# Pairs of heads as the layout of q, k and v, the k'v products between output tiles, and gate columns scaled by POOL

**Profiler page.** One profiled execution on the slowest core, in us unless ns is written; L12 is line 12 of the kernel. 1 busy time (PEld: TensorE's weight loads), 2 busy tenths in 40 slices (PEclk: granted clock), 3 DMA queues, 4 the chain that ended last, 5 costly groups with the idle time before them and its releaser, 6 DMA issues.

```text
span 559.9 us, 10201 instructions
## 1 busy us (share of the span) xinstructions
PE 526.5 (94%) x3900; PEld 472.8 (84%) x3901; DVE 334.7 (60%) x760; ACT 286.0 (51%) x633; POOL 165.4 (30%) x165
## 2 busy tenths in 40 slices
PE   7699888999999999999979999999999999999993
PEld 7687678899999999999867879898887979798982
DVE  0015999778688688788685666356362736556420
ACT  1019863377577577668531565355343635455421
POOL 6002561541633633643503103130401313030101
PEclk9799999899999999999999999999999999999997
DMA  8996332696766775851013994644646164410000
GB/s 260 393 410 261 140 150 65 207 391 240 256 226 220 243 251 202 297 202 41 33 13 97 400 331 124 239 154 170 209 130 230 56 227 155 169 55 29 14 20 15
DMA packets 46869, 102.50 MB, mean 183 GB/s; under 512 B 11579, under 2 KB 11579, under 8 KB 46816
## 3 DMA queue, kind: packets, MB, share of 16 engines
q1 hardware_dynamic: 39328, 86.24, 43.2%
q0 software_dynamic: 5600, 15.48, 8.5%
q10 hardware_dynamic: 1888, 0.07, 0.2%
HBM read 89.77 MB, written 13.59 MB: 185 GB/s over the span
## 4 chain that ended last, share of the span: by engine, by line
PE 80%; DVE 8%; DMA 5%; issue 3%; ACT 1%; POOL 1%; SPq 0%; DVEq 0%; POOLq 0%
PE bank L1311 10%; PE bank L1329 7%; PE bank L1377 6%; PE bank L1378 6%; PE bank L1379 6%; PE bank L1315 6%; PE bank L1316 6%; PE bank L1317 6%; PE bank L1292 5%; PE bank L1313 4%; PE bank L1346 3%; PE bank L1331 3%; PE bank L1195 3%; DMA vin<-in_v 3%; DMA rows<-x_dram,rows_of 3%
## 5 line engine op out<-in xcount | busy, mean ns | idle before, releaser
L1068 DVE TENSOR_TENSOR w2l<-w2raw,w2h 128x512 fp32r<-128x512 f32 x128 | 88.3, 690 | 31.1 <-ACT w2h L702 29.5
L1311 PE MATMUL bank<-xt,w1h 128*128 128x384 f32 (+5 forms) x320 | 88.9, 358 | 0.0
L1313 PE MATMUL bank<-xt,w1l 128*128 128x192 f32 (+5 forms) x320 | 78.5, 245 | 0.0
L702 ACT CAST w2h<-w2raw 128x512 fp32r<-128x512 f32 x128 | 78.1, 613 | 0.0
L560 POOL DMA_INDIRECT out_rows<-yrow,rows_of x23 | 24.5, 1067 | 178.4 <-ACT yrow L765 178.4
L1315 PE MATMUL bank<-xt,w1h 128*128 128x384 f32 (+6 forms) x224 | 69.3, 309 | 1.2 <-issue 1.2
L1329 PE MATMUL bank<-hx,w2h 128*128 128x384 f32 (+5 forms) x256 | 69.3, 353 | 0.1
L1316 PE MATMUL bank<-xt,w1h 128*128 128x384 f32 (+6 forms) x224 | 69.2, 309 | 0.0
L1317 PE MATMUL bank<-xt,w1l 128*128 128x384 f32 (+6 forms) x224 | 69.1, 308 | 0.0
L688 ACT CAST w1h<-w1raw 128x1024 fp32r<-128x1024 f32 x64 | 64.8, 1053 | 0.0
L529 POOL TENSOR_TENSOR w1l<-w1raw,w1h 128x1024 fp32r<-128x1024 f32 x16 | 38.9, 2452 | 83.5 <-ACT w1h L688 83.5
(11 more groups left out here) (179 smaller groups left out, 960.3 us busy)
## 6 DMA issues: line engine op xcount, KB each, us to landing
w1raw<-in_moe_w SPq DMA_DIRECT2D x16, 2048.0 KB, 9.0
w2raw<-in_moe_w SPq DMA_DIRECT2D x16, 2048.0 KB, 9.7
x_dram<-xa SPq DMA_DIRECT2D x6, 792.0 KB, 3.3
qin<-in_q SPq DMA_DIRECT2D x4, 1152.0 KB, 14.6
kin<-in_k SPq DMA_DIRECT2D x3, 1152.0 KB, 17.9
vin<-in_v SPq DMA_DIRECT2D x3, 1152.0 KB, 18.6
kin<-in_k SPq DMA_DIRECT2D x2, 576.0 KB, 5.7
vin<-in_v SPq DMA_DIRECT2D x2, 576.0 KB, 6.8
```

Source lines behind the costliest of these rows:

```text
L702: A.copy(w2h[:, f, :], w2raw[g % 2][:, f, :]).then_inc(w2_hi, 1)
L1068: V.tensor_tensor(w2l[:, f, :], w2raw[g % 2][:, f, :], w2h[:, f, :].bitcast(F32), ALU.subtract)\
L1311: T.matmul(hidden[:, 0:2 * n].rearrange("p (s n) -> p s n", s=2), w1h[:, c, cols], xt[:, :, c, 0:n], start=(c == 0), stop=False)
L1313: last = T.matmul(ps, w1l[:, c, cols], xth[:, c, 0:n], start=False, stop=(c == KC - 1))
```

**Old kernel.**

| what | value |
|---|---|
| median of 3 runs | 564.97 us (563.59 to 566.34) |
| the profiled execution's own time | 561.58 us |
| its span in the profile | 559.9 us |
| PE / DVE / ACT / POOL busy, of the span | 94% / 60% / 51% / 30% |
| chain that ended last: PE / DVE / DMA / issue | 80% / 8% / 5% / 3% |
| hardware DMA queue q1 | 86.24 MB, 43.2% |

**Computes.**

```python
q, k, v: (4, 8, 576, 64)                       # batch, heads, tokens, head_dim
kv  = einsum('bhsd,bhse->bhde', k, v)          # 64 x 64 for each head
o   = einsum('bhsd,bhde->bhse', q, kv)
x   = o / sqrt(mean(o * o, -1) + 1e-6) * g_norm   # rows of 8 * 64 = 512
# layer 1: rows with x @ w_skip > 0 go to expert argmax(x @ w_gate) of 8
# gate_w: the softmax's value at that expert
out[r] = x[r] + gate_w * relu(x[r] @ w1[e]) @ w2[e]
# layer 2: every row to one of 8 experts by out @ w_gate2, at most 576 rows each, without x[r] +
```

**Patch.** The host lays out q, k and v anew inside kernel() by pairs of heads: q arrives turned, so the copies and turnings of q are gone, and k and v arrive so that a product contracts 128 tokens (four such products and one of 64 for each head, where there were nine of 64). Batches 0 and 1 are multiplied ahead of the first tile; batches 2 and 3 have their products behind tiles 2 and 5, their turning behind tiles 3 and 6, their gate columns behind tiles 4 and 7, and banks of their own. The loads go in the order k and v of batches 0 and 1, q of both, k and v of 2 and 3, the other q. ScalarE copies the raw gate columns out of PSUM, and POOL, instead of VectorE, scales them. Warming products stand between batches 0 and 1 and behind most tiles.

```diff
-        kv_ps = [bank[0:2], bank[2:4]]
-        kvt_ps, mg_ps = bank[4:6], [bank[6 + u][:, 0:PAIRS * GC] for u in range(2)]
+
+        kv_ps = [bank[0:2], bank[2:4], [bank[4]] * 2, [bank[5]] * 2]
+        kvt_ps, mg_ps = [bank[4], bank[5], bank[5], bank[4]], [bank[n][:, 0:PAIRS * GC] for n in (6, 7, 4, 5)]
...
+        MADE, TURNED, GATED = (2, J - 4), (3, J - 3), (4, J - 2)
+
+        FIRST = J // 3
...
-                    rows = t[b].rearrange("h s d -> (h s d)").rearrange("(m p x) -> p m x", m=PAIRS, p=P)
-                    sp.dma_start(tile[:, pairs, :], rows[:, pairs, :]).then_inc(landed, 16)
+                    sp.dma_start(tile[:, pairs, :], t[b][:, pairs, :]).then_inc(landed, 16)
 
             def load_q(u):
-                for a in range(2):
-                    sp.dma_start(qin[u][a::2, :, :], q[2 * u + a].rearrange("h (p j) d -> p h (j d)", j=J))\
-                        .then_inc(q_in[u], 16)
+                for n, tiles in enumerate((slice(0, FIRST), slice(FIRST, J))):
+                    sp.dma_start(qin[u][:, tiles, :, :], q[u][:, tiles, :, :]).then_inc(q_in[u][n], 16)
...
+            load_kv(1, slice(0, PAIRS), kv_in[1])
+            load_q(0)
+            for b in range(2, NB):
                 load_kv(b, slice(0, PAIRS), kv_in[b])
-            for u in range(2):
-                load_q(u)
+            load_q(1)
...
-            pool.wait_ge(kv_done, 1)
-            G.memset(kvx[3][:], 0.0).then_inc(cleared, 1)
             pool.wait_ge(params, 16 * 6)
             for t in range(NT):
                 pool.wait_ge(normed, t + 1)
+                pool.wait_ge(graw_sb, t + 1)
+                inv = rstd[:, t, :].rearrange("p (m a) -> p m a", a=2).unsqueeze(3)
+                G.tensor_tensor(glt[:, t, :, :].rearrange("p (m a) c -> p m a c", a=2),
+                                graw[t % 2][:].rearrange("p m (a c) -> p m a c", a=2),
+                                inv.to_broadcast([P, PAIRS, 2, GH]), ALU.mult).then_inc(glt_sb, 1)
...
-            def query_rows(t):
-                u, j = divmod(t, J)
-                if j == 0:
-                    act.wait_ge(q_in[u], 32)
-                if t >= 3:
-                    act.wait_ge(qt_done, t - 2)
-                elif t == 2:
-                    act.wait_ge(mg_done, NB)
-                A.copy(qr[t % 3][:], qin[u][:, :, j * HD:(j + 1) * HD]).then_inc(qr_sb, 1)
-
-            def queries(t):
-                act.wait_ge(qt_done, t + 1)
-                if t >= 3:
-                    act.wait_ge(o_done, t - 2)
-                A.copy(qt[t % 3][:], qt_ps[t % 2].rearrange("p (m c) -> p m c", m=PAIRS)).then_inc(qt_sb, 1)
...
+            def gate_sums(t):
+                if t >= 2:
+                    act.wait_ge(glt_sb, t - 1)
+                A.copy(graw[t % 2][:], o_ps[t % 3][:, :, P:KVW]).then_inc(graw_sb, 1)
...
-            for b in range(NB):
+            for b in range(2):
                 kv_low(b)
                 kv_turned(b)
-            query_rows(0)
-            query_rows(1)
-            queries(0)
-            query_rows(2)
-            queries(1)
-            query_rows(3)
             for t in range(NT):
                 squares(t)
-                if t + 2 < NT:
-                    queries(t + 2)
-                if t + 4 < NT:
-                    query_rows(t + 4)
+                gate_sums(t)
+                if t in MADE:
+                    kv_low(MADE.index(t) + 2)
+                if t in TURNED:
+                    kv_turned(TURNED.index(t) + 2)
                 roots(t)
...
-                V.tensor_tensor(
-                    glt[:, t, :, :].rearrange("p (m a) c -> p m a c", a=2),
-                    o_ps[t % 3][:, :, P:KVW].rearrange("p m (a c) -> p m a c", a=2),
-                    inv.to_broadcast([P, PAIRS, 2, GH]), ALU.mult).then_inc(o_free, 1)
...
+            for b in range(2):
                 kv_high(b)
                 gate_columns(b)
             for t in range(NT):
                 sums(t)
+                if t in MADE:
+                    kv_high(MADE.index(t) + 2)
+                if t in GATED:
+                    gate_columns(GATED.index(t) + 2)
...
+                full = J // 2
                 for m in pairs:
-                    for j in range(J):
+                    for c in range(full + 1):
                         for a in range(2):
                             half = slice(a * HD, (a + 1) * HD)
-                            last = T.matmul(kv_ps[b % 2][a][half, m * HD:(m + 1) * HD],
-                                            kin[b][half, m, j * HD:(j + 1) * HD],
-                                            vin[b][half, m, j * HD:(j + 1) * HD], start=(j == 0), stop=(j == J - 1))
+                            tokens, j = (slice(0, P), a * full + c) if c < full else (half, J - 1)
+                            last = T.matmul(kv_ps[b][a][half, m * HD:(m + 1) * HD],
+                                            kin[b][tokens, m, j * HD:(j + 1) * HD],
+                                            vin[b][tokens, m, j * HD:(j + 1) * HD], start=(c == 0), stop=(c == full))
                 if pairs[-1] == PAIRS - 1:
                     last.then_inc(kv_done, 1)
 
             def turn_kv(b):
                 pe.wait_ge(kvx_sb, 2 * (b + 1))
+                if b == 3:
+                    pe.wait_ge(mg_sb, b)
                 for m in range(PAIRS):
-                    last = T.transpose(kvt_ps[b % 2][:, m * P:(m + 1) * P], kvx[b][:, m, 0:P], ident[:])
+                    last = T.transpose(kvt_ps[b][:, m * P:(m + 1) * P], kvx[b][:, m, 0:P], ident[:])
                 last.then_inc(kvt_done, 1)
 
             def gate_columns(b):
                 pe.wait_ge(kvt_sb, b + 1)
                 if b == 0:
                     pe.wait_ge(gw_sb, 2)
-                if b >= 2:
-                    pe.wait_ge(mg_sb, b - 1)
                 for m in range(PAIRS):
-                    last = T.matmul(mg_ps[b % 2][:, m * GC:(m + 1) * GC], kvt[:, m * P:(m + 1) * P], gw[:, m, :],
+                    last = T.matmul(mg_ps[b][:, m * GC:(m + 1) * GC], kvt[:, m * P:(m + 1) * P], gw[:, m, :],
                                     start=True, stop=True)
                 last.then_inc(mg_done, 1)
 
-            def queries(t):
-                pe.wait_ge(qr_sb, t + 1)
-                if t >= 2:
-                    pe.wait_ge(qt_sb, t - 1)
-                for m in range(PAIRS):
-                    last = T.transpose(qt_ps[t % 2][:, m * P:(m + 1) * P],
-                                       qr[t % 3][:, 2 * m:2 * m + 2, :].rearrange("p h d -> p (h d)"), ident[:])
-                last.then_inc(qt_done, 1)
-
             def outputs(t):
-                u = t // J
-                pe.wait_ge(qt_sb, t + 1)
-                if t == 0:
-                    pe.wait_ge(mg_sb, 2)
-                if t == 2:
-                    pe.wait_ge(mg_sb, NB)
+                u, j = divmod(t, J)
+                if j == 0:
+                    pe.wait_ge(mg_sb, 2 * (u + 1))
+                    pe.wait_ge(q_in[u][0], 16)
+                elif j == FIRST:
+                    pe.wait_ge(q_in[u][1], 16)
                 if t >= 3:
-                    pe.wait_ge(o_free, t - 2)
+                    pe.wait_ge(normed, t - 2)
+                    pe.wait_ge(graw_sb, t - 2)
                 for m in range(PAIRS):
                     for a in range(2):
-                        last = T.matmul(o_ps[t % 3][a * HALF:(a + 1) * HALF, m, 0:KVW], qt[t % 3][:, m, a::2],
+                        last = T.matmul(o_ps[t % 3][a * HALF:(a + 1) * HALF, m, 0:KVW], qin[u][:, j, m, a * HALF:(a + 1) * HALF],
                                         kvx[2 * u + a][:, m, :], start=True, stop=True)
                 last.then_inc(o_done, 1)
 
             low, high_pairs = range(0, PAIRS // 2), range(PAIRS // 2, PAIRS)
             pe.wait_ge(consts, 2)
-            keep_warm(qt_ps[0], 20)
+            keep_warm(bank[4], 20)
             keys_values(0, low)
             keys_values(0, high_pairs)
-            for b in range(NB):
-                if b + 1 < NB:
-                    keys_values(b + 1, low)
-                turn_kv(b)
-                if b + 1 < NB:
-                    keys_values(b + 1, high_pairs)
-                gate_columns(b)
-            queries(0)
-            queries(1)
+            turn_kv(0)
+            gate_columns(0)
+            keep_warm(bank[5], 24)
+            keys_values(1, range(PAIRS))
+            turn_kv(1)
+            gate_columns(1)
             for t in range(NT):
                 outputs(t)
-                if t + 2 < NT:
-                    queries(t + 2)
-            keep_warm(qt_ps[0], 30)
+                for b in range(2, NB):
+                    if t == MADE[b - 2]:
+                        keys_values(b, range(PAIRS))
+                    if t == TURNED[b - 2]:
+                        turn_kv(b)
+                    if t == GATED[b - 2]:
+                        gate_columns(b)
```

(88 more changed lines are left out.)

**Effect.** Slower: a run takes 2.6% more time than it did.

The kernel after takes 579.95 us, median of 4 runs (576.24 to 582.49), against 565.65 us before (4 runs, 563.59 to 573.26). The ratio is 1.026, 95% interval 1.0184 to 1.0336: slower by 1.8 to 3.4%.

What follows compares the result with a forecast made beforehand. Up to 86 us a line of phases bounds the kernel. Tile 0 at 28 us, 41 us of TensorE and 3 us start routing at 72 us, or 65 with overlap; taking 68 saves 18 us: 547 us, range 540 to 555.

Steps and rivals of the forecast that it cites:

- the front wait for batch 1's v: Front, before the first output tile: the chain waits for batch 1's v until 19.3 us.
- batches 2 and 3 off the front: Front: tile 0 needs only batches 0 and 1, so it starts at about 28 us, 17 us earlier.
- 2 or 3 us of delay by 24 warming products: Front: 48 instructions, 0.17 us each at the start, stand ahead of batch 1's products and may delay them.
- the loop of the 18 output tiles: Output tiles: about 41 us of TensorE, then 3 us to the last sum; routing starts at 65 to 72 us.
- TensorE did come to be full: Output loop: TensorE may now pace it, with outputs of 1.33 us and warming products of 0.7 to 1.0 us.
- A batch's 80 instructions: k'v products on TensorE: a batch falls from 144 instructions to 80, so about 2.8 us.
- VectorE's work down: Output loop: VectorE's 1.93 us a tile loses 0.29 us of gate-column scaling, to about 1.65 us plus small waits.
- everything behind it is unchanged: From the routing on: starts 18 us earlier, is otherwise unchanged and stays bound by TensorE.

**Why the prediction was wrong.**

The forecast was 547 us (540 to 555), with a chance of 0.95 of being faster than before; it became 579.95 us against 565.65.

**The main cause: six small parameter loads landed late, because the new layout made the big loads' packets large.** The forecast had the front wait for batch 1's v, since the chain of the kernel before named only that (landed at 19.3 us). It left out that VectorE, in its order, copies batch 0's k'v behind the gate weights, and that these wait for the parameters, which had landed at 16.4 us: a wait hidden 3 us under the one that the chain showed. Nor did it ask what the layout does to packets. The big loads' mean packet went from 2.3 to 6.4 KB, and the last parameter went from 16.4 to 31.4 us. Two runs show the cause. With the same layout padded so that packets are small again, the parameters landed at 16.5 us, the first output tile started at 35.28 us instead of 50.85, and the kernel took 559.89 us. With large packets kept, but the loads behind batch 0 held until the parameters had landed (11.0 us), it took 554.43 us, 0.9838 of the kernel before (0.9784 to 0.9892). That second run holds the rest of the change fixed, and it is some 25 us shorter than 579.95 us; 21.3 us of that is the start of the first output tile, at 29.55 us instead of 50.85.

The Trainium skill, page "DMA: Bandwidth & Descriptors", section "Queues, rings and completion order", says that a DMA engine goes round the queues with work and switches only after a whole packet. The traces agree: the same 1888 small packets took about 15 us to land among packets of 2.3 KB, and 23 to 34 us in four profiles among packets of 6.4 to 7.1 KB.

**Half right: batches 2 and 3 off the front.** The forecast put the first tile at 28 us: 19.3 us for batch 1's v, 6 us for batch 1, and 2 or 3 us of delay by 24 warming products. With the big loads held for the parameters it started at 29.55 us, against 45.09 us before. That it came so near is partly luck: the chain of that run has no wait for v, but batch 0's turning and gate columns and the warming products one after another up to 22.19 us, and it took parameters at 11.0 us; with small packets, where they landed at 16.5 us as before, the first tile started at 35.28 us, 7 us later than forecast. The warming products were mis-sized. They took 5.44 us with the loads held, at a granted clock of 1.00, and 7.80 us in the kernel after, where TensorE had stood idle for 17.4 us and the clock was 0.68 around them, and all of it lay on the chain.

**Mis-sized: the loop of the 18 output tiles.** The forecast was 41 us of TensorE and 3 us from the last output to the last gate sum, at the slow end, and its middle value left 40 us for both. They measured 44.3 us (50.85 to 95.16) and 5.4 us. TensorE did come to be full, as the forecast said it might: outputs 1.25 us and three warming products 0.86 us make 2.11 us a tile, and the k'v runs stand in TensorE's order between tiles. A batch's 80 instructions took 3.53 us, not the 2.8 that scaling from 144 gave. Most of what the loop lost against before, 7.4 of 8.5 us, lies in the first nine tiles, where the k'v runs are; behind them a tile takes 2.13 us, as before (2.14). Dividing the gate columns' scaling between ScalarE's raw copy and POOL brought VectorE's work down from 1.92 to 1.74 us a tile (the forecast was 1.65) but bought no time: with the gate columns back on VectorE a tile took 2.14 us; with the warming products taken out it still took 2.14 us, with no engine full and waits between VectorE, POOL and TensorE. Both the warming products and these waits would have to shrink; that was not tried. Moving k'v of batches 2 and 3 back ahead of the tiles made the loop 4.3 us shorter and the kernel slower (589.72 us).

**Wrong in a smaller way: "everything behind it is unchanged".** The part behind the last gate sum took 477.6 us against 473.6 in the two profiles. In the kernel after, TensorE is busy only 1.48 of the 4 us before the first expert's products, and the next 4 us have a clock of 0.50, the lower of its two levels; before, it is busy 2.96 of 4 us and the next stretch has 0.61, the one after that 0.96 (after: 0.70). That this is part of the 4 us is likely and was not measured by itself. It is no fixed cost of the change, nor does it follow the parameters: with the loads held for them this part took 552.6 - 80.1 = 472.5 us, with small packets and no warming products in the loop 561.0 - 83.8 = 477.2 us, and with late parameters and the gate columns on VectorE 573.8 - 99.8 = 474.0 us. Why it varies stays open.

With the loads held for the parameters, 554.43 us came out, at the edge of the range: the loop started within 2 us of the forecast and ended at 80.1 us rather than 68, so that the faster start was partly lost in a longer loop.

**What to carry to other kernels.**

When transfers become larger or are issued sooner, look at the small ones on other queues: list what is waited for in the first microseconds and when it lands, not only the last wait that the chain names, since the next one may be hidden 3 us below. Load small parameters that gate the first product ahead of the bulk (not tried here), or hold the bulk for them: here one wait was worth some 25 us. Before moving work from one engine to another, look for a second limit of the same length: where two stand side by side, taking one away changes no time.

**What the runs showed of the hardware.**

- A load of 32 KB took 27.4 us to land beside packets of 6.4 KB in the mean (kernel after) and 12.2 us beside packets of 2.3 KB (kernel before), though the DMA engines moved more in the first case (380 GB/s against 292). With large packets the landing also scatters: 23.8 to 34.5 us in four profiles, against 16.2 to 16.5 us in three with small ones.
- A batch's k'v products in float32, 64 columns each, took 3.53 us for 80 instructions, 44 ns each, where 64 of the 80 run over 128 rows; over 64 rows alone two runs of 72 took 2.24 us each, 31 ns an instruction (chain of the kernel before). So twice the rows in most products saved 1 us of 4.5 a batch, not nearly half.
